# Splitting the down-projection weights in every block instead of storing and reloading the split

## The edit

The buffer `dn_kept`, its stores and its loads are gone. For every pair, `d_raw` is loaded (512 KB), ScalarE makes the top and GpSimd the rest, in all three blocks of a layer. The load for pair n+3 stands in the queue's program at the down projection of pair n and waits for the rest of pair n+2, since there is one `d_raw`.

```diff
             def dn_rest(q):
-                n = prepared_dn(q)
-                pool.wait_ge(dn_hi, n + 1)
+                pool.wait_ge(dn_hi, q + 1)
...
-                elif n + 2 < QS and prepared_dn(n + 2) is not None and n + 2 != Q2 + 1:
+                elif n + 2 < QS and n + 2 != Q2 + 1:
                     dn_rest(n + 2)
...
-            def load_rows(n):
-                if n >= 1:
-                    sp.wait_ge(dn_lo, n)
-                sp.dma_start(d_raw[:], w_out[n] if n < PAIRS[0] else w_out2[n - PAIRS[0]]).then_inc(d_landed, 16)
+            def load_rows(q):
+                if q >= 1:
+                    sp.wait_ge(dn_lo, q)
+                at = rows_of_dn(q)
+                sp.dma_start(d_raw[:], w_out[at] if q < Q2 else w_out2[at - PAIRS[0]]).then_inc(d_landed, 16)
...
-            def keep_dn(q):
-                sp.wait_ge(dn_lo, prepared_dn(q) + 1)
-                sp.dma_start(dn_kept[kept_dn(q)], dn_w[:, q % 2].rearrange("p a c n -> p (a c n)").bitcast(F32)
-                             ).then_inc(dn_stored[q % 2], 16)
...
-            def load_dn(q):
-                sp.wait_ge(y_done, y_before(q - 1))
...
-                sp.dma_start(dn_w[:, q % 2].rearrange("p a c n -> p (a c n)").bitcast(F32), dn_kept[kept_dn(q)]
-                             ).then_inc(dn_landed[q % 2], 16)
...
-                    if n + 2 < QS:
-                        if prepared_dn(n + 2) is None:
-                            load_dn(n + 2)
-                        else:
-                            if prepared_dn(n + 2) + 1 < PREP_DN:
-                                load_rows(prepared_dn(n + 2) + 1)
-                            keep_dn(n + 2)
+                    if n + 3 < QS:
+                        load_rows(n + 3)
...
             def down(q):
-                if prepared_dn(q) is None:
-                    pe.wait_ge(dn_landed[q % 2], 16 * dn_loads(q))
-                else:
-                    pe.wait_ge(dn_lo, prepared_dn(q) + 1)
+                pe.wait_ge(dn_lo, q + 1)
                 pe.wait_ge(g_lo, 4 * q + 4)
...
             def dn_top(q):
-                n = prepared_dn(q)
-                act.wait_ge(d_landed, 16 * (n + 1))
+                act.wait_ge(d_landed, 16 * (q + 1))
                 if q >= 2:
                     act.wait_ge(y_done, y_before(q - 1))
-                    if prepared_dn(q - 2) is not None:
-                        act.wait_ge(dn_stored[q % 2], 16 * dn_stores(q - 2))
                 nc.scalar.copy(dn_w[:, q % 2, 0], d_raw[:]).then_inc(dn_hi, 1)
...
-                elif n + 2 < QS and prepared_dn(n + 2) is not None and n + 2 != Q2 + 1:
+                elif n + 2 < QS and n + 2 != Q2 + 1:
                     dn_top(n + 2)
```

More of the change, by code:

```diff
@@ L50, in linear_attention_then_two_mlps @@
     PREP_UP = PAIRS[0] + 2 * PAIRS[1]
-    PREP_DN = PAIRS[0] + PAIRS[1]
     YN = 2 * KC
@@ L57, in linear_attention_then_two_mlps @@
     up_kept = nc.dram_tensor("up_kept", [PREP_UP, P, 2 * OPS * 256], F32, kind="Internal").ap()
-    dn_kept = nc.dram_tensor("dn_kept", [PREP_DN, P, 4 * DM], F32, kind="Internal").ap()
     with ExitStack() as ctx:
@@ L155, in linear_attention_then_two_mlps @@
         up_landed = [sem(f"up_landed{i}") for i in range(3)]
-        dn_stored = [sem(f"dn_stored{i}") for i in range(2)]
-        dn_landed = [sem(f"dn_landed{i}") for i in range(2)]
         diff_set, x_hi, x_lo = sem("diff_set"), sem("x_hi"), sem("x_lo")
@@ L173, in kept_up, with rows_of_dn @@
             return u % PAIRS[0] if u < U2 else PAIRS[0] + (u - U2) % (2 * PAIRS[1])
[L175 to L180, removed]
+        def rows_of_dn(q):
             return q % PAIRS[0] if q < Q2 else PAIRS[0] + (q - Q2) % PAIRS[1]
@@ L188, in up_loads @@
             return sum(prepared_up(n) is None for n in range(u % 3, u + 1, 3))
[L190 to L194, removed]
         def home_up(u):
             return u % PAIRS[0] if u < U2 else U2 + (u - U2) % (2 * PAIRS[1])
-        def home_dn(q):
-            return q % PAIRS[0] if q < Q2 else Q2 + (q - Q2) % PAIRS[1]
         def y_before(q):
@@ L442, in load_up @@
                              ).then_inc(up_landed[u % 3], 16)
-            def load_dn(q):
-                sp.wait_ge(y_done, y_before(q - 1))
-                if prepared_dn(q - 2) is not None:
-                    sp.wait_ge(dn_stored[q % 2], 16 * dn_stores(q - 2))
-                sp.wait_ge(dn_stored[home_dn(q) % 2], 16 * dn_stores(home_dn(q)))
-                sp.dma_start(dn_w[:, q % 2].rearrange("p a c n -> p (a c n)").bitcast(F32), dn_kept[kept_dn(q)]
-                             ).then_inc(dn_landed[q % 2], 16)
             def load_early():
@@ L462, in load_late @@
                 load_rows(1)
-                keep_dn(0)
                 load_blocks(4)
@@ L466, in load_late @@
                 load_rows(2)
-                keep_dn(1)
             sp.dma_start(w_diag[0:D, 0, :], w_phi).then_inc(w_phi_in, 16)
```

## The program it belongs to

```python
h = x @ w_in                                   # layer 1: 512 -> 2048
x = np.maximum(h, 0.0) ** 2 @ w_out            #          2048 -> 512
gate = 1.0 / (1.0 + np.exp(-(x @ w_gate)))     # layer 2: 512 -> 1536, twice
out = (gate * (x @ w_val)) @ w_out2            #          1536 -> 512
```

## Baseline

| what | value |
|---|---|
| median of 3 runs | 1030.99 us (1030.88 to 1031.42) |
| the profiled execution, its own time | 1032.85 us |
| span of the profiled execution | 1031.1 us |
| TensorE (PE) matmul busy | 1001.4 us (97%) |
| VectorE (DVE) / ScalarE (ACT) / GpSimd (POOL) busy | 59% / 40% / 50% |
| chain that ended last | PE 89%, DVE 4%, issue 3%, POOL 3%, ACT 1%, DMA 0% |
| `dn_w` loaded from `dn_kept` | 28 issues of 1024 KB, median 4.8 us to landing |
| `dn_w` stored to `dn_kept` | 14 issues of 1024 KB, median 8.3 us |
| `d_raw` loaded | 14 issues of 512 KB, median 6.3 us |
| all DMA | 191.77 MB, 186 GB/s mean |

### Profiler output for the unedited kernel

The page is one execution under the profiler, slowest core; times in us unless marked ns, Lnnn a source line. Parts: engine busy times, 40 slices in busy tenths (PEclk is TensorE's granted clock), DMA queues, the critical chain, the costliest instruction groups (busy, mean ns, idle before and its releaser), DMA issues.

```text
span 1031.1 us, 15746 instructions
## 1 busy us (share of the span) xinstructions
PE 1001.4 (97%) x5856; PEld 960.3 (93%) x5856; DVE 611.4 (59%) x959; ACT 410.7 (40%) x650; POOL 512.0 (50%) x517
## 2 busy tenths in 40 slices
PE   7899999988999999999999999999999999999998
PEld 6899999978999999999999899998899998999997
DVE  5577778973545644556445665556555556565555
ACT  5777777774543343333424442433311112211110
POOL 4633333499975533334325898999631113431111
PEclk9999999998999999999999999999999999999999
DMA  7222224118777555444643525877775656665531
GB/s 201 71 71 69 78 82 130 48 58 302 305 277 260 189 203 206 184 164 164 223 165 113 216 113 235 312 282 292 295 246 200 228 195 212 231 241 207 201 113 62
DMA packets 45215, 191.77 MB, mean 186 GB/s; under 512 B 22240, under 2 KB 24288, under 8 KB 32096
## 3 DMA queue, kind: packets, MB, share of 16 engines
q1 hardware_dynamic: 45008, 190.72, 51.8%
q10 hardware_dynamic: 144, 0.20, 0.1%
HBM read 134.81 MB, written 56.10 MB: 185 GB/s over the span
## 4 chain that ended last, share of the span: by engine, by line
PE 89%; DVE 4%; issue 3%; POOL 3%; ACT 1%; SPq 0%; POOLq 0%; DVEq 0%; ACTq 0%; DMA 0%
PE y_ps L678 19%; PE ab_ps L657 15%; PE bd_ps L657 15%; PE y_ps L682 14%; PE a_ps L657 6%; PE d_ps L657 6%; PE num_ps L582 5%; PE proj_ps L533 5%; PE kv_ps L552 4%; DVE x_diff L1003 2%; PE q_tr_ps L564 1%; POOL x_ops L334 1%; DVE den L955 1%; DVE x L1056 1%; PE kv_ps L546 1%
## 5 line engine op out<-in xcount | busy, mean ns | idle before, releaser
L325 POOL TENSOR_TENSOR g_split<-hid,g_split 128x384 fp32r<-128x384 f32 x168 | 166.4, 1024 | 347.8 <-ACT g_split L889 347.8
L1056 DVE TENSOR_TENSOR x<-y_ps,x 128x384 f32<-128x384 f32 (+1 forms) x258 | 155.4, 603 | 117.5 <-PE y_ps L678 73.2
L678 PE MATMUL y_ps<-g_split,dn_w 128*128 128x384 f32 x1152 | 208.4, 338 | 5.8 <-issue 5.4
L678 PEld LDWEIGHTS y_ps<-g_split,dn_w 128*128 128x128 f32 x1152 | 202.1, 190 | 9.5 <-issue 6.2
L657 PE MATMUL ab_ps<-x_ops,up_w 128*128 128x384 f32 x900 | 173.1, 338 | 3.0 <-DVE hid L1029 2.4
L657 PE MATMUL bd_ps<-x_ops,up_w 128*128 128x384 f32 x900 | 165.7, 334 | 0.0
L657 PEld LDWEIGHTS ab_ps<-x_ops,up_w 128*128 128x128 f32 x900 | 159.2, 189 | 5.4 <-DVE hid L1029 2.5
L657 PEld LDWEIGHTS bd_ps<-x_ops,up_w 128*128 128x128 f32 x900 | 156.9, 188 | 0.0
L682 PE MATMUL y_ps<-dn_w,g_split 128*128 128x512 f32 x648 | 153.9, 393 | 1.2 <-DVE x L1056 1.2
L682 PEld LDWEIGHTS y_ps<-dn_w,g_split 128*128 128x128 f32 x648 | 120.3, 188 | 31.0 <-DVE x L1056 5.9
L1041 DVE TENSOR_TENSOR hid<-bd_ps,hid 128x384 f32<-128x384 f32 x150 | 83.4, 558 | 89.5 <-PE bd_ps L657 88.7
(11 more groups left out here) (66 smaller groups left out, 1191.6 us busy)
## 6 DMA issues: line engine op xcount, KB each, us to landing
up_w<-up_kept SPq DMA_DIRECT2D x40, 1792.0 KB, 7.4
up_kept<-up_w SPq DMA_DIRECT2D x20, 1792.0 KB, 8.4
dn_w<-dn_kept SPq DMA_DIRECT2D x28, 1024.0 KB, 4.8
dn_kept<-dn_w SPq DMA_DIRECT2D x14, 1024.0 KB, 8.3
d_raw<-w_out SPq DMA_DIRECT2D x14, 512.0 KB, 6.3
q_in<-q_t SPq DMA_DIRECT2D x8, 576.0 KB, 4.0
out<-x SPq DMA_DIRECT2D x18, 256.0 KB, 6.2
v_one<-v_n SPq DMA_DIRECT2D x32, 128.0 KB, 3.4
```

Source lines behind the costliest of these rows:

```text
L325: nc.gpsimd.tensor_tensor(g_split[:, q % 2, 1, at, :], hid[:, u % 4, at, :], g_split[:, q % 2, 0, at, :].bitcast(F32), ALU.subtract).then_ ...
L678: mm = nc.tensor.matmul(y_ps[:, o % 2, 0:HALF], dn_w[:, q % 2, wp, c, n % KC * P:(n % KC + 1) * P], g, start=c == 0 and m == 0, stop=c == ...
L1056: nc.vector.tensor_tensor(to, of, to, ALU.add).then_inc(y_summed, 1)
```

## Measured

Slower: a run takes 0.8% more time than it did.

The change made the kernel slower: 1040.88 us (median of 5 runs, 1038.02 to 1042.89) against 1031.42 us for the kernel before (5 runs), a ratio of 1.008 with a 95% interval of 1.0063 to 1.0097. A second comparison of the same kernel gave 1042.54 against 1032.09 us, 1.0106 (1.0088 to 1.0123). The ratios here are estimated over the runs of a comparison; they are not the quotients of the two medians. The first profiled execution was the fastest of its five, 1038.02 us, with a span of 1036.2 us: 5.1 us more than the span before. The profiled execution of the kernel before took 1032.85 us, more than its median, so that the two profiles show only about half of the 9.5 us between the medians.

A forecast was written before the change was run, and what follows sets the result against it. TensorE, busy for 97% of the span, was taken to set the time. Two block starts at 1 us each, less perhaps 0.5 us in the first blocks, gave 1032.5 us, range 1030.0 to 1036.0.

The forecast's parts named there:

- Removing 28 loads and 14 stores of split weights frees nothing by itself: Whole kernel: DMA holds none of the chain that ended last, so only a little queueing in each layer's first block is freed.
- In the middle of a block the added ScalarE and GpSimd work fits: Mid-block: added work is over some 3.7 us after a down projection ends; the next up projection lasts above 7 us.
- At the two block starts inside the first layer the large ReLU comes 0.4 to 2.4 us late: First layer: ScalarE waits for the second pair's load, landing after 4.3 to 6.3 us; each start loses near 1 us.
- Inside the second layer four up projections come before the first down projection, and the same delay is hidden: Second-layer block starts: the late ReLU costs nothing, since four up projections precede the first down projection.
- strongest way to a slower end: Loads take 6.3 us or more at both starts, and the blocked queue delays a second-layer up-projection load: about 1037 us.
- What a wait of TensorE costs: First-layer block starts: the delay counted as 0.4 to 2.4 us lost at each, with no clock term named.

## Afterwards

### Why the prediction was wrong

The forecast was no change to slightly slower (1032.5 us, 1030.0 to 1036.0); the kernel took 1040.88 us against 1031.42 before. The main cause is a DMA queue held up at two places in the second layer. The load of the third pair's unsplit rows waits for GpSimd's split of the second pair, and the weights of the block's fourth up projection, which stand behind it in the same in-order queue, went out at 766.5 us instead of 759.0 at the first place, so that TensorE waited 1.9 and 2.1 us for them. With that load moved behind the weights, and all 28 added splits kept, the kernel took 1032.09 us against 1032.33 before, a ratio of 1.0008. With no split added, but the queue of the kernel before held up at the same two places for longer and longer, TensorE waited 0.8, 1.9 and 5.1 us for the weights and the ratio rose from 1.0018 to 1.0054 and 1.0077. A hold as long as the change's own gave the 1.0054; in the changed kernel the weights also took over 1 us longer to land (8.6 and 9.2 us instead of 7.4 and 8.1), for which the 512 KB load ahead of them is the likely cause, not a shown one.

Point by point:

- *Removing 28 loads and 14 stores of split weights frees nothing by itself.* Right. DMA held none of the chain before, TensorE's work stayed at 1001.4 us, and with the added splits kept but the queue not held no gain showed (1032.09 against 1032.33 us).
- *In the middle of a block the added ScalarE and GpSimd work fits.* Right in the middle, but not towards the end of two blocks. Where VectorE makes the next block's operand differences, the GpSimd subtraction of the down weights now falls on the same microseconds; two differences took 2.12 us instead of 1.02, and TensorE waited 0.5 us, and 0.6 us at the other place. The Trainium skill, page "SBUF — State Buffer", section "SBUF: two separate sides", says that a VectorE operation with two inputs in SBUF and a GpSimd operation that reads SBUF take turns at a shared port pair. These differences have two SBUF inputs, and the trace agrees with its 2.12 and 3.02 us.
- *At the two block starts inside the first layer the large ReLU comes 0.4 to 2.4 us late.* Wrong by the size of one term. The wait at the load was there (8.91 us of ScalarE), but the load landed 3.4 us after its issue, not 4.3 to 6.3: those were the times of loads in the first block of a layer, where weights are stored too. In the changed kernel the loads in the first blocks took 5.9 and 7.3 us in the median and those in the later blocks 3.5 and 3.4 us. The ReLU then still waited 0.72 us for VectorE, and the down projection began after the same 0.43 us of idling as before. With the change in the first layer alone the kernel took 1033.29 us, a ratio of 1.0012.
- *Inside the second layer four up projections come before the first down projection, and the same delay is hidden.* This is the step that failed. It followed the delay along one path, ScalarE to GpSimd to the down projection, where the slack is real. It did not follow it along the queue that carries the next loads: second pair's load, ScalarE's copy, GpSimd's subtractions, third pair's load, six output stores (4.2 us to issue), and then the weights of the block's fourth up projection. These had some 5.4 us to spare before the change, and were sent 7.5 us later. The forecast named this blocked queue only as its strongest way to a slower end, with about 1037 us, and joined to loads of 6.3 us or more, which did not come.
- *What a wait of TensorE costs.* The forecast priced a wait at its own length. In the fastest execution of the changed kernel (1038.02 us) that held: 4.0 us of waits for weights, 1.1 us behind the differences, and the full clock behind the former. Another of 1041.87 us shows the same 4.0 us, and a granted clock of 0.83 over ten microseconds behind each wait, in which TensorE ran for a part at the lower of its two levels, 1.2 instead of 2.4 GHz. 0.17 of ten microseconds, twice, is 3.4 us. Over all ten runs of the changed kernel the mean granted clock was 0.990, against 0.993 for the kernel before beside the last five; 0.003 of 1035 us is an estimated 3 us. With the load moved, and so without the waits, it was 0.993, against 0.992 before. So of the 9.5 to 10.5 us between the medians about 4 are waits for weights, 1 is the waits behind the differences and 3, by this estimate, are clock; the rest, 1.5 to 2.5 us, stays open. The low stretches lie behind the waits, and the lower mean goes when the waits go; that the one brings the other was not tried by itself.

### What to carry to other kernels

When a change puts a new wait into a DMA queue's program, list what stands behind it in that queue and when each of those transfers is wanted; the transfer that suffers need not have anything to do with the change. A load that waits for its buffer belongs behind the loads that could go at once: here moving one load, at two places, brought the ratio from 1.008 back to 1.0008. And a short wait of the matrix engine should be priced above its own length when its clock can fall behind it.

### What was not expected of the hardware

Waits of TensorE of only 1.8 to 2.8 us were followed by a lower granted clock in some executions and not in others of the same kernel: with waits of 2.2 and 1.8 us the clock was 0.83 in the ten microseconds behind each, with 1.9 and 2.1 us in another execution it stayed at 1.00. The kernel with the queue held longest, and no split added, shows both in one execution: 1.00 behind a wait of 2.3 us and 0.83 behind one of 2.8 us. And the 512 KB loads of the changed kernel landed in 3.3 us at the least and 3.5 us in the median, against a median of 6.3 us in the kernel before, where all of them lay in the first blocks beside the weight stores.
